# Splitting the last weight sets one turn later, and evenly, in a fused linear-attention and MLP kernel

## The diff under test

The split of a weight set at f = 3 in the output steps of tile 1 goes away, and in the last phase turn f splits set f + 1 and not set f + 2. The number of splits is the same. ScalarE and VectorE are changed alike; TensorE's and the transfers' order is not.

```diff
-SPLIT_AGAIN = (1, 3)
...
 # ScalarE
             for f in range(1, F2):
                 round_gated(N1 + F2 + f, g1_ready, f, g1(f))
-                if f in SPLIT_AGAIN:
+                if f == 1:
                     for _ in range(2):
                         weight_hi(w)
                         w += 1
...
             for f in range(1, F2):
                 copy_gate(f)
                 round_gated(N1 + 2 * F2 + f, gate_ready, f, g[:, f % 2, :])
-                if f + 2 < F2:
+                if f + 1 < F2:
                     for _ in range(2):
                         weight_hi(w)
                         w += 1
...
 # VectorE
             for f in range(F2):
                 split_gated(N1 + F2 + f, g1(f))
-                if f in SPLIT_AGAIN:
+                if f == 1:
                     for _ in range(2):
                         weight_lo(w)
                         w += 1
...
             for f in range(1, F2):
                 gate(f)
                 split_gated(N1 + 2 * F2 + f, g[:, f % 2, :])
-                if f + 2 < F2:
+                if f + 1 < F2:
                     for _ in range(2):
                         weight_lo(w)
                         w += 1
```

## What the kernel has to compute

```python
def _moe_ref(x, w_in, w_out):
    h = x @ w_in                          # [1536, 512] @ [512, 2048]
    g = np.maximum(0.01 * h, h)
    return g @ w_out                      # [1536, 2048] @ [2048, 512]

def _moe2_ref(x, w1, w2, w3, w_out):
    a = x @ w1                            # [1536, 512] @ [512, 1024]
    b = x @ w2
    h = a * b @ w3                        # w3 @ w_out is formed first in the kernel
    return h @ w_out

def reference(**kwargs):
    attn_out = _attn_ref(**attn_kwargs)   # B, H, S, D = 2, 8, 768, 64; blocks of 64
    x = attn_out.transpose(0, 2, 1, 3).reshape(B * S, H * D)
    x = _moe_ref(x=x, **moe_kwargs)
    return _moe2_ref(x=x, **moe2_kwargs)
```

## The kernel as it stood

| | before |
|---|---|
| median of three runs | 535.86 us |
| the profiled execution, its own time | 535.64 us |
| its span in the profile | 533.8 us |
| TensorE matmul busy | 528.0 us (99%) |
| VectorE busy | 265.7 us (50%) |
| ScalarE busy | 172.1 us (32%) |
| GpSimd busy | 93.9 us (18%) |

### Profiler output for the unedited kernel

How to read it: one execution, slowest core, us unless ns; L and a number is a source line. 1 busy time by engine, 2 the same in 40 slices (tenths; PEclk the granted TensorE clock), 3 DMA queues, 4 the chain that set the end, 5 groups by cost and what they waited for, 6 DMA issues and landing times.

```text
span 533.8 us, 9078 instructions
## 1 busy us (share of the span) xinstructions
PE 528.0 (99%) x3652; PEld 433.0 (81%) x3652; DVE 265.7 (50%) x387; ACT 172.1 (32%) x299; POOL 93.9 (18%) x89
## 2 busy tenths in 40 slices
PE   8999999999999999999999999999999999999997
PEld 6788877777788888888888888888888888888885
DVE  5657365576633422222423778586777744322322
ACT  5434233233423322222313235442222214332221
POOL 2223231212000000000001994222222200000000
PEclk9999999999999999999999999999999999999999
DMA  8997663432230000000001121011211110105002
GB/s 289 345 400 250 229 228 119 140 119 82 81 87 31 1 0 1 0 1 0 1 0 41 39 60 59 2 39 55 65 41 39 39 41 29 51 2 196 1 1 79
DMA packets 22344, 43.85 MB, mean 82 GB/s; under 512 B 3344, under 2 KB 3352, under 8 KB 22304
## 3 DMA queue, kind: packets, MB, share of 16 engines
q1 hardware_dynamic: 19824, 35.66, 19.9%
q10 hardware_dynamic: 2448, 7.62, 4.2%
q0 software_dynamic: 32, 0.00, 0.0%
HBM read 38.03 MB, written 5.25 MB: 81 GB/s over the span
## 4 chain that ended last, share of the span: by engine, by line
PE 99%; issue 0%; ACT 0%; DVE 0%; DVEq 0%
PE acc L969 14%; PE acc L970 14%; PE acc L971 14%; PE hid L969 13%; PE hid L970 12%; PE hid L971 12%; PE hid L1188 5%; PE hid L1189 5%; PE hid L1190 5%; PE hid L1001 1%; PE hid L1028 1%; PE hid L1015 1%; PE hid L1039 1%; PE hid L1061 1%; PE acc L1039 0%; PE acc L1028 0%
## 5 line engine op out<-in xcount | busy, mean ns | idle before, releaser
L969 PE MATMUL acc<-g_hi,wb 128*128 128x512 f32 x286 | 112.1, 392 | 0.0
L970 PE MATMUL acc<-g_lo,wb 128*128 128x512 f32 x286 | 111.4, 390 | 0.0
L971 PE MATMUL acc<-g_hi,wb 128*128 128x512 f32 x286 | 111.3, 389 | 0.0
L969 PE MATMUL hid<-xy_hi,wa_hi 128*128 128x512 f32 x256 | 100.5, 393 | 0.0
L970 PE MATMUL hid<-xy_lo,wa_hi 128*128 128x512 f32 x256 | 99.7, 390 | 0.0
L971 PE MATMUL hid<-xy_hi,wa_lo 128*128 128x512 f32 x256 | 99.6, 389 | 0.0
L822 DVE TENSOR_TENSOR g<-g,hid 128x512 f32<-128x512 f32 (+1 forms) x48 | 33.0, 687 | 97.3 <-ACT g L618 97.1
L618 ACT ACTIVATE g<-hid 128x512 f32<-128x512 f32 (+1 forms) x48 | 28.7, 598 | 135.5 <-PE hid L971 135.5
L750 DVE TENSOR_TENSOR g_lo<-g,g_hi 128x512 fp32r<-128x512 f32 (+1 forms) x64 | 51.1, 798 | 39.7 <-ACT g_hi L624 32.9
L969 PEld LDWEIGHTS acc<-g_hi,wb 128*128 128x128 f32 x286 | 53.7, 188 | 11.5
L971 PEld LDWEIGHTS acc<-g_hi,wb 128*128 128x128 f32 x286 | 53.7, 188 | 11.3
(11 more groups left out here) (129 smaller groups left out, 642.8 us busy)
## 6 DMA issues: line engine op xcount, KB each, us to landing
stage<-weights SPq DMA_DIRECT2D x88, 256.0 KB, 3.4
w_out_place<-attn ACTq DMA_DIRECT2D x12, 512.0 KB, 4.8
outT<-x_hi_place SPq DMA_DIRECT2D x11, 256.0 KB, 3.4
x_hi_place<-attn SPq DMA_DIRECT2D x4, 512.0 KB, 7.6
w_dram<-x_lo_place SPq DMA_DIRECT2D x8, 256.0 KB, 6.3
w_out_place<-attn SPq DMA_DIRECT2D x4, 512.0 KB, 9.0
stage<-w_dram SPq DMA_DIRECT2D x8, 256.0 KB, 2.7
x_lo_place<-attn SPq DMA_DIRECT2D x2, 512.0 KB, 6.1
```

Of the source, the lines that this page charges most:

```text
L969: nc.tensor.matmul(out, w_hi, a_hi, start=first, stop=False)
L970: nc.tensor.matmul(out, w_hi, a_lo, start=False, stop=False)
L971: return nc.tensor.matmul(out, w_lo, a_hi, start=False, stop=final)
```

## Expected

The prediction took TensorE to bound the kernel, busy 528.0 of 533.8 us. Six late turns at 0.8 to 1.0 us, so 5 to 6 us, on 535.9 us gave 541.7 us, between 540.2 and 543.0.

## Measured

Slower: a run takes 1.1% more time than it did.

The changed kernel takes 541.68 us (541.51 to 543.20), against 535.85 us before in the same comparison: 1.0109 times, interval 1.0083 to 1.0135. It is slower by 5.8 us; the interval puts the loss between 4.4 and 7.2 us. The profiled execution took 541.92 us, with a span of 540.1 us; that span is 6.3 us longer than the one before.

What follows compares the result with a forecast made beforehand.

Steps and rivals of the forecast that it cites:

- work moved on ScalarE and VectorE counts only where TensorE waits: Whole kernel: moved work counts only where TensorE must wait; taking a split out of the second output phase wins nothing.
- the first lo part misses its reader by about 1.0 us: Last phase, turn f = 2: weight load at 486.40 needs the lo part done at about 487.40; wait about 1.0 us.
- the second lo part is in time: Last phase: second lo part comes 0.6 us after the first, before the gate's second half, 2.7 us after the first.
- each turn is as late again, and six turns are: Last phase, sets 2 to 7: TensorE's wait delays the next copy, nothing is caught up; 5 to 6 us in all.
- The size of a turn, 0.8 to 1.0 us: Wait per last-phase turn: about 1.0 us if the weight load waits, 0.8 if only the matmul is held.
- The other side: Last phase: casts slip in before the gate's own work, split ready, time stays 535.9 us; within 0.3% given 0.06.
- the later stores do no harm: Stores of the first outputs: issued one turn later, still ending long before the tail.

## Review

### Why the prediction was right

The prediction was 541.7 us (540.2 to 543.0), and the kernel took 541.68 us. In each turn of the last phase TensorE runs one output step and then the gate product of slice f + 1, whose weights are the two tiles of set f + 1. The main cause of the slowdown is that the first lo part of that set (the remainder that VectorE forms once ScalarE has cast the hi part) is now finished behind the gate's own work of the same turn, and TensorE waits for it in six turns. A turn grew from 8.16 to 9.20 us, which over six turns is 6.2 us, and the span grew by 6.3. With only the first tile of each set split one turn earlier, and all else as changed, the kernel took 535.21 us, the same as before (1.0002 times, 0.9993 to 1.0012).

- **That work moved on ScalarE and VectorE counts only where TensorE waits: right.** TensorE was busy 99% of the span before. With the set taken out of the output steps of tile 1, but split ahead of the gate's work in the last phase, the time was 535.61 us (1.0004 times): that part alone is worth nothing either way.
- **That the first lo part misses its reader by about 1.0 us: right.** The trace of the kernel before had the lo part done 3.3 us after the gate's copy began (487.40 - 484.10) and the reader's weight load 2.3 us after it (486.40 - 484.10). In the changed kernel the same lo part ends 3.3 us after the copy again (488.45 - 485.15), and the load starts at 488.55.
- **That the second lo part is in time: right.** With the first tile split a turn earlier and the second left in the turn that reads it, there was no wait for either and no time lost. In the changed kernel all six waits stand in front of a gate's first matmul.
- **That each turn is as late again, and six turns are: right.** With three late turns in place of six (the turn at f = 3 split two sets) the span was 536.9 us, three steps of 1.04 us above the 533.8 us before. The delay repeats because it is a loop: a late gate gives a late copy, and all that stands behind the copy, the next lo part among it, moves with it.
- **The size of a turn, 0.8 to 1.0 us: slightly too small, at 1.04.** The prediction took 1.0 us if the weight load waits and 0.8 if only the matmul does. Neither is quite what happened. The load waits: without the wait it would have started at 487.45, 1.00 us before the lo part ended, and it started 0.10 us after that end (488.45 to 488.55). But the matmul then followed its load after 0.03 us and not after the usual 0.22, which gives 0.19 back, and the matmuls right behind the gap lost another 0.11. That is 1.00 + 0.10 - 0.19 + 0.11, or 1.02 of the 1.04 us. The last three terms were not in the prediction, and they nearly cancel.
- **The hit to 0.02 us: luck.** The sum of the prediction was 6 x 0.8 to 6 x 1.0, or 4.8 to 6.0 us; the turns lost 6.2 and the span 6.3. The medians lie 5.8 us apart, with an interval of 4.4 to 7.2.
- **The other side, that the casts would slip in ahead of the gate's work: it did not happen.** The casts stood behind the rounding in program order, and the trace shows them there (rounding at 486.49, casts at 487.02).
- **That the later stores do no harm: right.** With the first tile split a turn earlier the stores were still issued 7 us later than in the kernel before (487.42 us, there 480.36), the window from 486 to 495 us moved 264 GB/s, and TensorE was busy all 9.00 us of it.

The waits that the profile lists, six times 0.75 or 4.5 us, are less than the 6.2 us that the turns lost. A matmul's duration of 0.39 us covers more than its distance of 0.227 us to the next, so 0.16 us of each gap still counts as busy, and the wider start behind the gap does too. The Trainium skill, "Perfetto Trace Analysis", section "Tensor Engine Instruction (MATMUL, LD_WEIGHTS)", says that a matmul's end is estimated from the instruction's size and a delay of SBUF and not observed. This trace fits that: the last matmul ahead of the gap, which has none right behind it, is given the same 0.39 us as its neighbours. The Trainium skill, "TensorE: Matmul & The Clock Gate", section "Step-by-step: what each phase is for", says that back to back one matmul's drain overlaps the next one's fill. The steady stream agrees: records of 0.39 us start 0.227 us apart. Whether that is also why the first matmul behind the gap is followed only after 0.31 us no run here shows; its weight load of 0.19 us, begun 0.03 us ahead of it and so not hidden, may be the reason as well.

### What to carry to other kernels

Where one engine is busy all the time, the other engines' work is free only until its result is read. Before a preparation is moved nearer to its reader, add up all that stands ahead of it in program order on both engines since the last event that the busy engine releases (here 3.3 us), and compare that with the work that the busy engine has in hand from the same event (here 2.3 us up to the weight load, not the matmul). In a loop the difference is paid in every turn, and half of the preparation may be the only late part: one tile of two split a turn earlier took the whole cost away. Measure such a loss by the distance of one event from turn to turn, not by the sum of the listed waits.

### What was not expected of the hardware

A resumed stream of matmuls costs more than the gap: the first matmul behind a wait was followed after 0.31 us and the next after 0.24 us, where the steady distance is 0.227 us, some 0.1 us in each of six turns. Why is open: no run varied it. The granted clock stayed at 1.00 in every window with such gaps.
